# Where the first expert chunk reads its flag, turns its rows and builds its tables

### What does this kernel compute?

```python
for t in range(S):                                   # 4 x 8 heads, S = 768, width 48
    state = alpha[:, :, t, :, None] * state + np.einsum('bhd,bhe->bhde', k[:, :, t], v[:, :, t])
    y[:, :, t] = np.einsum('bhd,bhde->bhe', q[:, :, t], state)
x = y.transpose(0, 2, 1, 3).reshape(3072, 384)
logits = xn @ en.T / tau                             # xn, en: rows over their norms, 8 experts
expert_idx = np.argmax(logits, axis=1)
gate_w = probs[np.arange(N), expert_idx]             # softmax of the logits
for e in range(8):
    h = np.maximum(x[mask] @ w1[e], 0.0)             # 384 -> 1024
    out[mask] = gate_w[mask, None] * (h @ w2[e])     # 1024 -> 384
h = np.maximum(np.maximum(x @ m1, x @ m2), x @ m3)   # 384 -> 768
out = h @ m_out
```

### What does the change do?

`low_ids` on GpSimd makes 12 of the 18 early low one-hots and VectorE the other six, while it waits for the rank. On PE the flag is read, the first half of the rows is turned, and only then is the branch taken; two warming matmuls and two of the three between the turnings go; the second half is turned after the first hidden tile's first part. `chunk_rows` stands ahead of the first split of x, and the other three tables move two hidden tiles earlier.

```diff
+NP_T = 2 * CH
         def low_ids(low, done):
-            for t in range(NE_T):
+            for t in range(NP_T):
...
                              h7[:, 0:E, :].rearrange("p e t -> p (e t)"), 0.0, ALU.mult, ALU.add).then_inc(r_run, 1)
+        for t in range(NP_T, NE_T):
+            low_onehot(t)
         dve.wait_ge(r_rank, 2)
...
+        chunk_rows()
         for n, (turned, ks, cs) in enumerate(first_a):
...
         def chunk(i, par, between=()):
             for f in range(KF):
                 h_low(i, f)
-                if f - 2 in range(len(between)):
-                    between[f - 2]()
+                if f < len(between):
+                    between[f]()
...
-        chunk(0, 0, (chunk_rows, chunk_counts, positions, make_gates))
+        chunk(0, 0, (chunk_counts, positions, make_gates))
...
-            if c < NE_T:
+            if c < NP_T:
                 pe.wait_ge(r_id, c + 1)
             else:
-                pe.wait_ge(r_id6, c - NE_T + 1)
+                pe.wait_ge(r_id6, c - NP_T + 1)
...
-        def lift_first():
-            for j, n in enumerate(RT):
+        def lift_first(half):
+            for j, n in list(enumerate(RT))[2 * half:2 * half + 2]:
...
-                if j < len(RT) - 1:
+                if j == 0:
                     keep_warm(1, bank[3])
...
                         if part:
                             last.then_inc(p_h, 1)
+                        elif f == 0:
+                            lift_first(1)
...
         pe.wait_ge(r_tab, 1)
-        with many_chunks(pe):
-            lift_first()
+        many = pe.value_load(many_t[0:1, 0:1], min_val=0, max_val=1)
+        lift_first(0)
+        with pe.If(many > 0):
             chunk(0, 0, 0)
...
         with pe.Else():
-            keep_warm(2, bank[3])
-            lift_first()
             for e in range(E):
                 chunk(e, e % 2, e)
```

More of the change, by code:

```diff
@@ L1130, in _ @@
             dve.wait_ge(x_out, CR + 16 * B)
-            dve.wait_ge(r_id, NE_T)
+            dve.wait_ge(r_id, NP_T)
             dve.wait_ge(act_UA, CR + 5 * NU)
@@ L1166, in _, with low_onehot @@
                 dve.wait_ge(r_add, n + 1)
+        def low_onehot(t):
+            d.tensor_scalar(low_id[t // CH][:, t % CH, :], iot_h[:], lowf[:, t:t + 1], tokno[:, t:t + 1],
+                            ALU.is_equal, ALU.mult).then_inc(r_id6, 1)
         dve.wait_ge(r_add, 4)
@@ L1200, in _ @@
         for t in range(NE_T, NT):
-            d.tensor_scalar(low_id[t // CH][:, t % CH, :], iot_h[:], lowf[:, t:t + 1], tokno[:, t:t + 1],
-                            ALU.is_equal, ALU.mult).then_inc(r_id6, 1)
+            low_onehot(t)
         link(d.tensor_copy(seven(rw["cnt"][:]), got[:, :, CH:CH + 1]))
@@ L1560, in _ @@
             rank_early(s_run, s_rank)
-            pe.wait_ge(s_id, NE_T)
+            pe.wait_ge(s_id, NP_T)
         pe.wait_ge(r_run, 2)
```

### Where does the old version spend its time?

The page is one execution under the profiler, slowest core; times in us unless marked ns, Lnnn a source line. Parts: engine busy times, 40 slices in busy tenths (PEclk is TensorE's granted clock), DMA queues, the critical chain, the costliest instruction groups (busy, mean ns, idle before and its releaser), DMA issues.

```text
span 744.3 us, 13441 instructions
## 1 busy us (share of the span) xinstructions
PE 704.7 (95%) x5303; PEld 621.7 (84%) x5304; DVE 317.3 (43%) x650; ACT 274.1 (37%) x589; POOL 348.2 (47%) x275
## 2 busy tenths in 40 slices
PE   5899999958979999999999999999999999999995
PEld 4788888845969999999999978888888888888884
DVE  7889998973752221212212153422323223223221
ACT  4889998761424344343443121111111111111100
POOL 5135454372648686775877918242240430430112
PEclk9999999988989999999999999999999999999999
DMA  9999894116152973624462124002002000000001
GB/s 191 206 198 199 211 209 115 67 67 207 37 187 93 305 205 125 241 83 161 137 177 76 59 94 156 0 22 92 12 26 77 21 21 0 22 21 0 22 22 42
DMA packets 131156, 78.32 MB, mean 105 GB/s; under 512 B 106088, under 2 KB 121200, under 8 KB 131088
## 3 DMA queue, kind: packets, MB, share of 16 engines
q1 hardware_dynamic: 121840, 61.08, 30.1%
q0 software_dynamic: 4320, 10.72, 4.3%
q10 hardware_dynamic: 4928, 5.62, 2.2%
HBM read 62.63 MB, written 14.77 MB: 104 GB/s over the span
## 4 chain that ended last, share of the span: by engine, by line
PE 76%; issue 13%; DVE 3%; POOL 2%; ACT 0%; POOLq 0%; ACTq 0%; DVEq 0%
PE bank L1613 43%; PE bank L1640 5%; PE bank L1641 5%; PE bank L1642 5%; PE bank L1384 3%; PE bank L1481 3%; PE bank L1422 3%; PE bank L1490 2%; PE bank L1588 2%; PE bank L1432 2%; PE bank L1375 1%; PE bank L1469 1%; POOL out L644 1%; PE bank L1411 1%; DVE lg L1045 0%
## 5 line engine op out<-in xcount | busy, mean ns | idle before, releaser
L1613 PE MATMUL bank<-yh,mh 128*128 128x512 f32 x324 | 126.9, 392 | 1.3 <-ACT tm L926 1.3
L1613 PE MATMUL bank<-yh,ml 128*128 128x512 f32 x324 | 127.5, 394 | 0.0
L644 POOL DMA_INDIRECT out<-oo,ids x24 | 23.7, 988 | 197.1 <-DVE oo L1324 197.1
L1293 DVE SCALAR_TENSOR_TENSOR hTl<-bank,hTh 128x432 fp32r<-128x432 f32 x64 | 38.6, 606 | 170.9 <-ACT hTh L864 129.3
L585 POOL TENSOR_TENSOR wsp<-raw,wsp 128x1536 fp32r<-128x1536 f32 x28 | 97.8, 3504 | 24.0 <-ACT wsp L882 23.8
L1613 PE MATMUL bank<-yl,mh 128*128 128x512 f32 x324 | 91.7, 391 | 0.0
L1613 PE MATMUL bank<-xh,wsp 128*128 128x432 f32 (+2 forms) x402 | 88.9, 357 | 0.0
L929 ACT CAST gh<-t 128x512 fp32r<-128x512 f32 x36 | 22.3, 621 | 152.2 <-DVE t L1335 152.2
L864 ACT ACTIVATE hTh<-bank 128x432 fp32r<-128x432 f32 x64 | 33.9, 531 | 118.5 <-PE bank L1613 98.1
L1613 PEld LDWEIGHTS bank<-xh,wsp 128*128 128x128 f32 x402 | 72.2, 188 | 3.7
L1640 PE MATMUL bank<-hTh,wsp 128*128 128x432 f32 x192 | 70.5, 367 | 5.1 <-DVE hTl L1293 5.1
(11 more groups left out here) (242 smaller groups left out, 1267.1 us busy)
## 6 DMA issues: line engine op xcount, KB each, us to landing
raw<-in_moe_w SPq DMA_DIRECT2D x14, 1536.0 KB, 6.4
expert_columns<-ye ACTq DMA_DIRECT2D x8, 648.0 KB
nat<-in_k SPq DMA_DIRECT2D x32, 144.0 KB, 3.1
nat<-in_q SPq DMA_DIRECT2D x32, 144.0 KB, 4.3
vt<-in_v SPq DMA_DIRECT2D x32, 144.0 KB, 3.0
attention_rows<-xc SPq DMA_DIRECT2D x4, 1152.0 KB, 6.9
yT_ff<-expert_columns SPq DMA_DIRECT2D x6, 768.0 KB, 4.4
nat<-in_alpha SPq DMA_DIRECT2D x30, 144.0 KB, 4.1
```

The source lines that it names most:

```text
L644: g.indirect_dma_start(out=out, out_offset=bass.IndirectOffsetOnAxis(ap=ids[:, i, 0:1], axis=0), in_=oo[i % 2][:], in_offset=None).then_in ...
L1293: d.scalar_tensor_tensor(hTl[:, f % 4, :], bank[f % 3][:, 0:CW], 0.0, hTh[:, f % 4, :].bitcast(f32), ALU.max, ALU.subtract).then_inc(d_h, 1)
L1613: last = mm(o, x, y, start=(n == 0), stop=(n == len(todo) - 1))
```

### How long did it take before?

| what | value |
|---|---|
| time, median of 3 (lowest to highest) | 746.5 us (743.54 to 749.76) |
| the profiled execution | 746.0 us, span 744.3 us |
| PE (TensorE) busy | 704.7 us, 95% |
| DVE (VectorE), ACT (ScalarE), POOL (GpSimd) busy | 43%, 37%, 47% |
| mean granted clock of TensorE over the span | 0.984 |
| the four gathers of chunk 0 on POOL, first start to last end | 167.18 to 172.12 us |
| `keep_warm(WARM_X)` on PE, its last matmul ends | about 171.3 us |
| `free_t`, which gives `r_tab` 2 (L1251), starts | 189.94 us |
| `idx` of chunk 1 on POOL (L568), idle before it | 190.86 us, 18.73 us |
| DVE idle ahead of L1179, which waits for PE | 1.43 us |
| six low one-hots on DVE (L1201) | 164.85 us, 1.47 us together |

### What was expected?

TensorE was taken to set the time, with two gaps around the change. Gains of 3.7 and 7.3 us sum to 11, less about 0.5 for new small waits: 736 us, range 732 to 741.

### What happened to the run time?

The kernel now needs 1.4% less time.

The kernel after takes 735.9 us (median; 733.92 to 736.83) against 746.1 us of the kernel before (743.54 to 749.76) on the same chip: a ratio of 0.9856, 95% interval 0.9809 to 0.9902. That is 10.2 us less. The profiled execution has a span of 733.9 us (744.3 before) and a mean granted clock of 0.989 (0.984).

The account below looks back on a forecast made before the run.

Parts of the forecast that it names:

- The collision: Chunk 0's last tiles: `pos_i` beside GpSimd's splits cost TensorE 5.12 us idle plus 2.2 us slow matmuls; earlier tables give 7.3.
- two helps: Chunk 0's last tiles: tables done near 185 us, before GpSimd's splits, and splits coming apart; together 7.3 us.
- The start: Chunk 0's start: flag read before turnings, branch hidden behind ScalarE's and VectorE's splitting; first product near 176 us, gain 3.7.
- The feared slow clock: Chunk 0's start: fewer warmings lower the clock for 20 us, costing some 17; slower by over 1% had chance 0.03.
- the second gap: Chunk 0's last tiles: TensorE idles 5.12 us for late `hTl`, then slow matmuls until 214.8 cost another 2.2 us.
- The one-hots: Before chunk 0: moving six from GpSimd gains 0, as VectorE's own last six end later, at 166.3 us.
- The 0.5 us for new small waits: Whole kernel: about 0.5 us deducted from the summed 11 us gain, for small waits the change adds.

### Why was the prediction right?

**Main cause.** The kernel became 10.2 us faster (746.1 to 735.9) for two reasons that add up. About 7 us come from one collision: VectorE's `pos_i`, a table of 18 numbers per partition, had been held for 13.82 us beside GpSimd's four weight splits (13.75 us), which made TensorE wait 5.12 us and run at 1.2 GHz (granted clock 0.50) for about 3.7 us afterwards. In the kernel before with one line moved, so that the splits wait for the tables, `pos_i` takes 0.18 us and the kernel 738.7 us against 747.3, as good as moving the tables. Some 3.5 us come from the start of the first chunk, and there from the warming matmuls that were dropped (matmuls whose results nothing uses, placed to keep TensorE's clock up): without them, but with the branch left where it was, the kernel took 736.1 us against 741.3 with them.

**The collision, predicted at 7.3 us: right.** It was read off as 5.12 us of gap and 2.2 us of slow matmuls. The second term is a little high: the nine matmuls behind the gap took 3.61 us (211.22 to 214.83) where 0.20 us each makes 1.8, and the four turnings (transposes of gathered rows) behind them 0.65 us instead of 0.52, together 1.9. The kernel after with only TensorE's part put back, which has the tables early, measured 7.0 us less than before from `inv_i` (the list of rows) to the dense stage, as 5.12 and 1.9 make it. The forecast named two helps, tables earlier than the splits, and splits that come apart. Both came: the tables were done at 187.3 us, the first split began at 189.31, and the first three ran 3.54 us apart as ScalarE delivered their parts. The second alone does not do: with only the rows table early (740.7 us against 745.8) four operations waited 0.90 to 3.65 us, each to the end of a split, and TensorE 2.04 us. The Trainium skill, "SBUF — State Buffer", section "Who interferes with whom", says that a VectorE instruction with two SBUF inputs contends with a GpSimd instruction that reads SBUF, and that whichever comes second is fully blocked until the other is done. The trace of that kernel agrees: 3.50, 3.65 and 3.34 us for such operations, one split each. The same section names `tensor_scalar` among those that can enter a two-port mode and contend with a single input, and says that a reduce never does; with the splits held for `pos_i` only, one took 1.35 us instead of 0.18 beside a split, while a reduce kept its 0.34. The 13.82 us differ from that rule, and the measurement decides: the hold lasted over four splits in a row, and by the trace `pos_i` began 0.03 us ahead of the first of them and was still the one that waited.

**The start, predicted at 3.7 us: right in size, by luck, and wrong in its reason.** Measured are 3.3 us (10.3 less the 7.0 of the tables) to 3.6 us (with the tables put back); the forecast's own figures, 180.46 to 176 less 0.9, make 3.6. The step was that the flag read takes half of the 2.82 us of idle time and the branch the other half, and that the branch then hides behind the splitting of the first half. The trace shows no gap at all for the flag: the first turning follows the warmings at once. The whole gap is the branch, and it did not shrink but moved behind the turnings, 3.36 us (172.95 to 176.31). Work on `xl`, the low part of the turned rows, covered 1.7 us of it, until 174.6; in the other 1.7 us TensorE waited for the branch alone. Two errors cancelled: the turnings began 1.2 us earlier than forecast (171.5 against 172.7) and the branch took 2 us longer than estimated (3.36 against 1.4), so that the first product came at 176.3 against 176. What pays is the dropped warmings: with the branch put back ahead of all turnings, and only the warmings left out, the kernel took 736.1 us, 0.9857 of before against 0.9856. With the warmings also put back it took 741.3.

The Trainium skill, "Runtime: NRT & Kernel Launch", section "Instruction fetch mechanics", says that a taken branch whose target lies outside the window of instructions at hand waits for a fetch. The traces agree. Each of the eight records a transfer of 16 KB on the instruction queue q8 at this gap: it begins between 0.69 us before and 0.44 us after the end of TensorE's last matmul, takes 0.92 to 1.43 us, and the next matmul starts 1.50 to 1.60 us after its end (in the kernel before 171.69 to 172.62, matmul at 174.13; in the kernel after 173.30 to 174.73, matmul at 176.31). That q8 serves TensorE is inferred from this timing; what fills the last 1.5 us no run shows.

**The feared slow clock: did not come.** The worry was that fewer warmings let the clock fall at the start of chunk 0, for 20 us and at a cost of 17. (The cost was over-counted: where 0.36 us stands for 0.20, 20 us at the lower level lose about 9.) The granted clock from 174 to 177 us was 1.00 in the kernel after, and it was the kernel before that ran there at 0.50, on warming matmuls: four pieces of them took 2.93 us (0.73 each), a stretch in which nothing useful was done. After the second gap the forecast of the clock's return was right, and it was part of the 7 us.

**The one-hots, predicted at 0: about right, but not tried alone.** From the end of the scan `run` to `inv_i` it was 7.35 us before and 7.19 after. Over all eight kernels it was 7.35 to 7.84 us with all 18 on GpSimd and 6.92 to 7.55 with twelve there, so a few tenths are possible. GpSimd's twelve end earlier (160.8 us instead of 165.5), but the last six of VectorE decide, as before.

**The 0.5 us for new small waits** was about the size of what is left over: the parts measured alone make 10.6 us, together 10.3.

### What carries over to other kernels?

When a tiny VectorE operation takes microseconds, look at what GpSimd does beside it; if the tiny one has two inputs in SBUF and its result stands ahead of something that TensorE needs, let GpSimd's long operations wait for it, or put it ahead of them. Before a restructuring gets the credit for an earlier start, run the old order with only the deletions that came along: here the dropped warming matmuls did all of it, 3.9 us within the traces from the list of rows to the dense stage, 0.8 of which was a shorter gap at the branch. Sum the gap and the slow stretch behind it when pricing a stall of TensorE; the second was 1.9 us on 5.1 here.

### What was not expected of the hardware?

- Beside splits in a row, operations with two SBUF inputs were held for one split each in one kernel (3.50 and 3.65 us), though another split followed, and `pos_i` was held for all four in two others (13.82 us both times). What differs in the traces is how the splits follow each other. Where the hold lasted one split, with only the rows table early, each next split had to wait for ScalarE and began 0.08 us after its part was ready (193.12 and 193.20, 196.66 and 196.74). Where it lasted four, ScalarE was 3 us ahead or more, and each split began just before the one ahead had ended by the trace (in the kernel before at 200.11, the first ending at 200.16). The add of a constant did slip through after one split although the next was ready, but it has one input in SBUF and is another kind of operation. That a short pause of GpSimd is what lets VectorE in fits these traces; no run tried it alone.
- The branch's idle time on TensorE varied from 2.02 to 3.36 us between kernels; it was 2.02 to 2.82 ahead of the turnings and 2.95 to 3.36 behind them. It follows the 16 KB transfer of instructions: in the three gaps under 2.5 us (2.02, 2.14, 2.43) that transfer began 0.69, 0.45 and 0.03 us before TensorE ran dry, in the other five 0.35 to 0.44 us after. Why it began earlier there was not tried.
- The warmings ahead of chunk 0 ran at 0.50 themselves (eight pieces in about 5 us in both kernels), and a gap of 2.8 us behind them was followed by 0.50 where warmings came next, while one of 3.36 us was followed by 1.00 where turnings had come between, and one of 2.02 us by 1.00 where turnings came next. The runs do not say which of the differences matters.
